# Attention contexts as full-width matmuls in every tile, with each head's half copied out by itself

## The diff under test

The contexts of all units take the form of tile 0: one matmul for each chunk pair with all 128 columns of `v` against all 128 queries of both heads. The result has twice the columns. Its off-diagonal blocks mix one head's values with the other's probabilities; they aren't read. ScalarE copies each head's block with an instruction of its own.

```diff
-        context = mix_ps[:, 2 * P:2 * P + 2 * CP].rearrange("p (c q) -> p c q", c=2)
+        context = mix_ps[:, 2 * P:4 * P].rearrange("p (c q) -> p c q", c=2)
...
                 for j in range(2):
-                    if first(A):
-
-                        mm = pe.matmul(ctx_at[:, j], v_at[:, c0 + j], probsT[:, u % 2, j], start=True, stop=True)
-                        continue
-                    for hd in range(2):
-                        rows = slice(hd * HDIM, (hd + 1) * HDIM)
-                        mm = pe.matmul(ctx_at[rows, j], v_at[:, c0 + j, rows],
-                                       probsT[:, u % 2, j, hd * CP:(hd + 1) * CP], start=True, stop=True)
+                    mm = pe.matmul(ctx_at[:, j], v_at[:, c0 + j], probsT[:, u % 2, j], start=True, stop=True)
                 mm.then_inc(context_ready, 1)
...
-                if first(A):
-                    for hd in range(2):
-                        rows = slice(hd * HDIM, (hd + 1) * HDIM)
-                        dst = x_raw[rows, p, c0 * CP:(c0 + 2) * CP].rearrange("p (c q) -> p c q", c=2)
-                        ins = nc.scalar.activation(dst, ctx_at[rows, :, hd * CP:(hd + 1) * CP], ACT.Copy)
-                else:
-                    ins = nc.scalar.activation(x_raw[:, p, c0 * CP:(c0 + 2) * CP], ctx_at, ACT.Copy)
+                for hd in range(2):
+                    rows = slice(hd * HDIM, (hd + 1) * HDIM)
+                    dst = x_raw[rows, p, c0 * CP:(c0 + 2) * CP].rearrange("p (c q) -> p c q", c=2)
+                    ins = nc.scalar.activation(dst, ctx_at[rows, :, hd * CP:(hd + 1) * CP], ACT.Copy)
                 ins.then_inc(context_copied, 1)
```

## The computation

```python
# per chunk of 32 queries, for each of 4 x 8 heads of 64:
scores = scale * q_c @ k_full.T        # k_full: 8 memory keys + 16 left + 32 + 8 right
a = softmax(scores)
out[chunk] = a @ v_full                # the "context"
x = out as [3072, 512]
h = x @ w_in;  x = (s * relu(h)**2 + b) @ w_out
h = x @ w_in2; y = (h - tanh(h)) @ w_out2
```

## Where the time went without the edit

| what | value |
|---|---|
| time, median of 3 (lowest to highest) | 1211.68 us (1211.62 to 1212.93) |
| the profiled execution's span | 1208.9 us |
| TensorE busy | 1192.5 us, 99% |
| VectorE busy / ScalarE busy | 515.0 us, 43% / 446.5 us, 37% |
| chain that ended last | PE 97%, DVE 1%, ACT 1%, DMA 1% |
| in it, PE mix_ps L304 / L287 | 3% / 2% |
| context matmuls, L304, 96x64 | 672 records, 38.0 us, mean 234 ns |
| copy of a context, L437, 128x128 | 84 of 274 ns |
| copy of one head's half, L435, 64x128, tile 0 | 271 ns |

### One profiled run, no edit

The page is one execution under the profiler, slowest core; times in us unless marked ns, Lnnn a source line. Parts: engine busy times, 40 slices in busy tenths (PEclk is TensorE's granted clock), DMA queues, the critical chain, the costliest instruction groups (busy, mean ns, idle before and its releaser), DMA issues.

```text
span 1208.9 us, 19129 instructions
## 1 busy us (share of the span) xinstructions
PE 1192.5 (99%) x7056; PEld 1112.3 (92%) x7056; DVE 515.0 (43%) x1422; ACT 446.5 (37%) x1126; POOL 7.6 (1%) x7
## 2 busy tenths in 40 slices
PE   6999999999999999999999999999999999999998
PEld 5899999999999999999999999999998999999997
DVE  5775545445435445454355423232323323232322
ACT  6654434334434434344344423232222223232322
POOL 0000000000000000000000200000000000000000
PEclk9999999999999999999999999999999999999999
DMA  8353121111121110110054201010000101010000
GB/s 255 127 167 130 34 66 63 50 52 58 65 78 49 65 62 33 65 62 33 0 180 134 70 1 53 0 52 0 29 23 0 52 0 52 0 52 0 26 1 27
DMA packets 24845, 68.41 MB, mean 57 GB/s; under 512 B 2928, under 2 KB 4464, under 8 KB 24816
## 3 DMA queue, kind: packets, MB, share of 16 engines
q1 hardware_dynamic: 19920, 52.08, 12.8%
q10 hardware_dynamic: 4896, 15.94, 4.1%
HBM read 55.43 MB, written 12.58 MB: 56 GB/s over the span
## 4 chain that ended last, share of the span: by engine, by line
PE 97%; DVE 1%; ACT 1%; DMA 1%; SPq 0%; issue 0%; ACTq 0%; DVEq 0%
PE h_ps L312 16%; PE h_ps L314 15%; PE h_ps L313 15%; PE acc_ps L344 7%; PE acc_ps L345 7%; PE acc_ps L335 7%; PE acc_ps L337 7%; PE acc_ps L336 7%; PE acc_ps L343 7%; PE score_ps L279 3%; PE mix_ps L304 3%; PE mix_ps L287 2%; DMA k_sb<-kwin_in 1%; PE acc_ps L300 0%; PE acc_ps L279 0%; DVE w_lo L548 0%
## 5 line engine op out<-in xcount | busy, mean ns | idle before, releaser
L312 PE MATMUL h_ps<-x_hi,w_hi 128*128 128x384 f32 x1024 | 354.5, 346 | 2.2 <-DVE x_lo L596 1.8
L314 PE MATMUL h_ps<-x_hi,w_lo 128*128 128x384 f32 x1024 | 344.2, 336 | 0.0
L313 PE MATMUL h_ps<-x_lo,w_hi 128*128 128x384 f32 x1024 | 343.6, 336 | 0.0
L455 ACT ACTIVATE act_tmp<-h_ps 128x384 f32<-128x384 f32 x256 | 125.6, 491 | 481.5 <-PE h_ps L314 481.5
L312 PEld LDWEIGHTS h_ps<-x_hi,w_hi 128*128 128x128 f32 x1024 | 192.6, 188 | 13.3 <-DVE x_lo L596 2.0
L313 PEld LDWEIGHTS h_ps<-x_lo,w_hi 128*128 128x128 f32 x1024 | 192.6, 188 | 4.8
L314 PEld LDWEIGHTS h_ps<-x_hi,w_lo 128*128 128x128 f32 x1024 | 192.3, 188 | 0.0
L607 DVE TENSOR_TENSOR act_tmp<-h_ps,act_tmp 128x384 f32<-128x384 f32 x128 | 71.3, 557 | 272.3 <-ACT act_tmp L455 272.3
L335 PE MATMUL acc_ps<-g_hi,w_hi 128*128 128x384 f32 x512 | 179.3, 350 | 0.0
L609 DVE SCALAR_TENSOR_TENSOR act_tmp<-act_tmp,sb_sb 128x384 f32<-128x384 f32 x128 | 79.0, 617 | 232.5 <-ACT act_tmp L455 232.4
L337 PE MATMUL acc_ps<-g_hi,w_lo 128*128 128x384 f32 x512 | 171.9, 336 | 0.0
(11 more groups left out here) (61 smaller groups left out, 946.7 us busy)
## 6 DMA issues: line engine op xcount, KB each, us to landing
w_raw<-w_in ACTq DMA_DIRECT2D x28, 512.0 KB, 3.6
q_sb<-qbd_in SPq DMA_DIRECT2D x30, 384.0 KB, 3.2
v_sb<-vwin_in SPq DMA_DIRECT2D x31, 288.0 KB, 4.1
k_sb<-kwin_in SPq DMA_DIRECT2D x30, 288.0 KB, 3.8
x_scratch<-y SPq DMA_DIRECT2D x8, 768.0 KB, 3.3
x_raw<-x_scratch SPq DMA_DIRECT2D x8, 768.0 KB, 5.1
out<-y SPq DMA_DIRECT2D x7, 768.0 KB, 3.9
w_raw<-w_in SPq DMA_DIRECT2D x2, 512.0 KB, 10.2
```

Source lines behind the costliest of these rows:

```text
L312: pe.matmul(h, wh, x_hi[:, k], start=(i == 0), stop=False, skip_group_check=True)
L313: pe.matmul(h, wh, x_lo[:, k], start=False, stop=False, skip_group_check=True)
L314: mm = pe.matmul(h, wl, x_hi[:, k], start=False, stop=(i == KD - 1), skip_group_check=True)
L455: nc.scalar.activation(act_tmp[:, m % 2], h_ps[:, m % 2, 0:TILE], ACT.Tanh if second(T0) else ACT.Relu).then_inc(act_done, 1)
```

## Expected

TensorE, busy for 99% of the span, was taken to bound the kernel; about 0.10 us back in each of 84 units gives 8 to 9 us, the ScalarE copy adding nothing: 1203.0 us, range 1200.5 to 1206.5.

## Measured

The edit saved 0.82% of the run time.

| kernel | median us (lowest to highest) | runs |
|---|---|---|
| before | 1212.31 (1211.62 to 1213.80) | 4 |
| changed | 1201.79 (1199.87 to 1202.36) | 4 |

The ratio is 0.9918 with a 95% interval of 0.9905 to 0.993: 0.7% to 0.95% faster, 8.5 to 11.5 us, against the forecast 8.7 us (1211.7 to 1203.0). The profiled execution spans 1200.6 us, against 1208.9 us before. TensorE is still busy for 99% of it.

What follows compares the result with a forecast made beforehand.

Steps and rivals of the forecast that it cites:

- Every tenth of a microsecond of a context on TensorE counts in full: Seven tiles' feed-forward steps carrying attention: each tenth of a microsecond saved on TensorE in 84 contexts shortens the kernel equally.
- The old context costs 0.58 us, with a gap of 0.25 us because half-width weight loads don't slip under the matmul before them: Between last down and second up matmul: 0.93 us less 0.35 ordinary; first half-width load idle 0.25 us.
- The two heads ran side by side: In the old half-width context on TensorE: the two halves overlap, so eight short records fit into little time.
- The new context costs 0.46 us, read from tile 0: Tile 0's existing full-width context: 0.63 us less 0.17; 0.46 to 0.49 in the loop, giving back about 0.10 per unit.
- The second copy on ScalarE is off the path: After each context: an added 0.27 us ScalarE copy per unit costs nothing, as ScalarE had 1.99 us idle behind the copy.
- The way by which it could have come out slower: Gap ahead of contexts stays, each unit loses about 0.1 us, kernel about 1220 us; slower by over 0.2% given 0.04.

## Looking back

### Why the prediction was right

In what follows a unit is two chunk pairs of two heads, 84 of them in the seven tiles. Its context is, for each chunk pair, either half-width (one matmul with 64 columns of weights for each head) or full-width (one with 128 columns for both heads), and its cost is the time from the start of the last down matmul to that of the second up matmul behind it, less two ordinary starts (0.35 us).

The time fell from 1212.31 us to 1201.79 us (ratio 0.9918, 0.9905 to 0.993), inside the forecast range of 1200.5 to 1206.5 us. **The main cause is that the full-width contexts do away with a toll of about 0.36 us that TensorE paid each time it went into a stretch of half-width matmuls and out again.** With the half-width stretch visited twice per unit in place of once, and the same matmuls otherwise, the kernel took 1241.35 us, 29.7 us more, which is 0.35 us for each of 84 visits; the same split of full-width contexts left the changed kernel at 1203.66 us. Without the toll the contexts' matmuls themselves cost more, 0.45 us in place of 0.22 us, so 0.13 us a unit is left, of which 0.12 us shows in a step.

- *Every tenth of a microsecond of a context on TensorE counts in full.* Right. A step with attention went from 5.39 us to 5.27 us, and 84 x 0.12 = 10.1 us, of the 10.5 us between the medians.
- *The old context costs 0.58 us, with a gap of 0.25 us because half-width weight loads don't slip under the matmul before them.* The cost, the gap and that it goes with the form: right. In the changed kernel the context's weight load starts within 0.01 us of the start of the matmul before it, and the 21 us of idle time ahead of these loads fell to 0.3 us. The reason was put too widely: it holds for the first load of a stretch, which has a full-width matmul before it. Behind a half-width matmul the next half-width load has no gap: with one head's contexts left out, 336 loads had the same 21.0 us of idle time as 672, and with two stretches a unit 672 loads had 42.2 us. What is paid goes by stretches and not by loads. The Trainium skill, TensorE: Matmul & The Clock Gate, Part 3, has it that a weight load overlaps matmuls in flight only where it addresses other row groups. The traces don't bear this out as a rule: full-width loads use the same rows and still start with the matmul before them, 0.17 us ahead of their own, and of the half-width loads only the first of a stretch sat idle; here the measurement decides. The same part of the Trainium skill also has loads into a background weight buffer pulled ahead of matmuls in flight. That would fit the full-width loads, but no run here shows which buffer a load went to.
- *The two heads ran side by side.* Right, and more fully than the rows of before could show: with one head's contexts left out the kernel took 1211.08 us beside 1211.80 us, so the second head was free. The same section of the Trainium skill (TensorE: Matmul & The Clock Gate, Part 3) describes small matmuls in different parts of the array as concurrent, and the trace agrees: four records and eight both took 0.45 us.
- *The new context costs 0.46 us, read from tile 0.* Right; in the loop it costs 0.45 us. The forecast allowed up to 0.49 us in the loop, a bound for which it gave no row, and so put the gain of a unit at about 0.10 us, where 0.12 us came. That makes up most of the distance from the forecast 8.7 us to the 10.5 us between the medians (8.5 to 11.5 us by the interval): the row of tile 0 could have been used as it stood.
- *The second copy on ScalarE is off the path.* Right. The kernel before with the two copies alone took 1211.29 us beside 1211.80 us (ratio 0.9999, 0.9989 to 1.0009), and 1.47 us of waiting is left behind the copies.
- *The way by which it could have come out slower: the gap belongs to the wait on the copied probabilities, or to the place, and the kernel takes about 1220 us.* It fell. With this wait moved three matmuls ahead, the gap stayed at 0.25 us and the time at 1212.46 us. In the place between the down and up matmuls, the full-width form shows no gap.

The change is a trade and not a saving of work. A full-width record costs 0.11 us whether it streams 64 or 128 queries: with one record for each head the kernel took 1241.52 us. The full form for a unit is 4 x 0.11 = 0.45 us; the half form is 0.36 us of toll and 0.22 us of records, 0.58 us. By these numbers, as an estimate, two units' contexts done one behind the other at half width would cost 0.36 + 0.44 = 0.80 us and at full width 0.90 us. That was not tried. The width of 64 by itself is not what waits, since only the first load of a stretch does; the toll goes with the change between full-width and half-width matmuls. What TensorE does in that time, and how the 0.36 us divide between the way in and the way out, isn't shown. Loads 96 columns wide, those of the transposes, show hardly any gap: 2.4 us of idle time before 176 of them in the kernel before.

### What to carry to other kernels

Read a small matmul's price from the start of the last big matmul before it to the second start behind it, less the ordinary starts: record lengths and counts of records say nothing of it. Where few half-width matmuls stand between full-width ones, price the way in and out of that form (here 0.36 us) against the wasted half of a full-width matmul (here 0.11 us for each full-width matmul, which leaves two records), and see whether they can be put together into longer stretches. Where another part of the kernel already uses the new form on the same shapes, its rows give the price.

### What the hardware showed that was not expected

The second head's half-width records cost no time at all: 1211.08 us with one head and 1211.80 us with two. And a short stretch at half clock comes early in some executions. Stretches of the changed kernel, and then of the kernel before (us, busy us of PE, PEld, DVE, ACT and POOL, granted clock, DMA share, GB/s):

```profile
36.00:38.00 2.00, 1.37 (x7) 1.13 (x6) 1.68 (x6) 1.28 (x6) 0.00 (x0) 0.50 0.01 3
38.00:40.00 2.00, 2.00 (x8) 2.00 (x8) 1.58 (x8) 1.01 (x4) 0.00 (x0) 0.50 0.00 0
40.00:42.00 2.00, 2.00 (x8) 2.00 (x7) 1.58 (x5) 1.69 (x6) 0.00 (x0) 0.50 0.52 127
```

```profile
36.00:38.00 2.00, 1.20 (x10) 1.03 (x9) 1.07 (x6) 1.23 (x3) 0.00 (x0) 1.00 0.01 5
38.00:40.00 2.00, 2.00 (x14) 2.00 (x14) 1.83 (x6) 1.02 (x6) 0.00 (x0) 1.00 0.00 0
40.00:42.00 2.00, 2.00 (x14) 1.82 (x13) 1.50 (x8) 2.00 (x6) 0.00 (x0) 1.00 0.10 41
```

From 36 to 42 us the changed kernel's TensorE ran at 1.2 GHz, behind the idle times at the end of tile 0's attention, and the kernel before at 2.4 GHz behind idle times much like them (from 32 to 36 us TensorE was busy for 2.2 of the 4 us in both). It is no mark of the change: the kernel before with only the wait moved had it too (0.50 from 36 to 42 us). The four executions of the changed kernel took 1202.36, 1202.04, 1201.54 and 1199.87 us at mean clocks of 0.995, 0.997, 0.999 and 1.000. Of 32 executions of the kernel before that ran beside the experiments, the 12 at 1.000 have a median of 1210.25 us and the 19 at 0.995 to 0.997 one of 1212.37 us. So the stretch goes with some 2 us, as an estimate from these medians, and makes up much of the spread; at like clocks the change gives back 10 us either way (1210.25 to 1199.87, and 1212.37 to 1202.36 and 1202.04).
